# Routing between attention and the experts: one table for the other parts, rows and gates in quarters, unread products of 512 columns

## What was changed

The tables of the other 52 parts become one of 156 columns (`others`: the ids and the two addends of the gates), with the ids' products `in_part * token` made by 24 multiplications of ScalarE instead of one operation of VectorE. The one-hot rows are written in four pieces instead of two, and so are `in_part` and the gates of the other parts. The first gates' last three operations are put behind the reading of the first ids. The unread products have 512 columns instead of 128, one for each step instead of two, and there are blocks of four at attention's end, ahead of and behind the last table, and of one or two in between. The wait for `scales_tabled` is gone, since `tabled` stands for both.

```diff
@@ -721,7 +721,7 @@
     REST = PARTS - SUB
     MAGIC = 1.5 * 2 ** 23
     zeros = sb("zeros", [P, P])
-    later, ones = sb("later", [P, P], F32R), sb("ones", [P, P], F32R)
+    later, ones = sb("later", [P, P], F32R), sb("ones", [P, 512], F32R)
     rank = sb("rank", [P, E])
     kT = sb("kT", [P, MAX_PER_EXPERT])
     rows = sb("rows", [P, P])
@@ -742,20 +742,23 @@
     tokens, needed = sb("tokens", [P, E + 1]), sb("needed", [P, 1])
     in_part = sb("in_part", [P, TILES, PARTS])
     in_row = sb("in_row", [P, TILES, P], F32R)
-    first_numbers, numbers = sb("first_numbers", [P, TILES, SUB], F32R), sb("numbers", [P, TILES, REST], F32R)
-    first_spread, spread = sb("first_spread", [P, TILES, 2, SUB], F32R), sb("spread", [P, TILES, 2, REST], F32R)
+
+    first_numbers, first_spread = sb("first_numbers", [P, TILES, SUB], F32R), sb("first_spread", [P, TILES, 2, SUB], F32R)
+    others = sb("others", [P, TILES, 3, REST], F32R)
     scale_parts = sb("scale_parts", [P, 2, TILES], F32R)
     found, empty = sb("found", [P, PARTS]), sb("empty", [P, PARTS])
-    cnt_ps, tot_ps, first_ps, first_scale_ps, tab_ps, scale_ps = (ctx.enter_context(nc.psum_tensor(n, [P, 512], F32))
-                                                 for n in ("cnt_ps", "tot_ps", "first_ps", "first_scale_ps", "tab_ps", "scale_ps"))
+    cnt_ps, tot_ps, first_ps, first_scale_ps, tab_ps, idle_ps = (ctx.enter_context(nc.psum_tensor(n, [P, 512], F32))
+                                                 for n in ("cnt_ps", "tot_ps", "first_ps", "first_scale_ps", "tab_ps", "idle_ps"))
 
     made, consts, step = sem("made"), sem("route_consts"), sem("route_step")
     shifted, exped, zsel, exped2 = sem("shifted"), sem("exped"), sem("zsel"), sem("exped2")
     hot_ready, counted = sem("hot_ready"), sem("counted")
     row_ready, first_ready, first_tabled = sem("row_ready"), sem("first_ready"), sem("first_tabled")
     first_spread_ready, first_scaled = sem("first_spread_ready"), sem("first_scaled")
-    numbers_ready, tabled = sem("numbers_ready"), sem("tabled")
-    spread_ready, scales_tabled, ids_ready, hi_ready = sem("spread_ready"), sem("scales_tabled"), sem("ids_ready"), sem("hi_ready")
+    part_ready, numbers_ready, spread_ready, tabled = sem("part_ready"), sem("numbers_ready"), sem("spread_ready"), sem("tabled")
+    ids_ready, hi_ready = sem("ids_ready"), sem("hi_ready")
+
+    QUARTER = TILES // 4
 
     at = {}
 
@@ -836,20 +839,20 @@
         link(vec.scalar_tensor_tensor(out=row, in0=part, scalar=-float(P), in1=pos, op0=ALU.mult, op1=ALU.add))
         at["row"] = n[0]
 
-        def rows_of(half):
-            some, shape = slice(half * (TILES // 2), (half + 1) * (TILES // 2)), [P, TILES // 2, P]
+        def rows_of(q):
+            some, shape = slice(q * QUARTER, (q + 1) * QUARTER), [P, QUARTER, P]
             vec.tensor_tensor(in_row[:, some], over(row[:, some], shape), each(rows[:], shape), ALU.is_equal).then_inc(row_ready, 1)
 
-        def spread_over(out, columns):
-
-            shape = [P, TILES, 2, columns.stop - columns.start]
-            return vec.tensor_tensor(out, in_part[:, :, columns].rearrange("p t (o c) -> p t o c", o=1).to_broadcast(shape),
-                                     scale_parts[:].bitcast(F32).rearrange("p i (t o) -> p t i o", o=1).to_broadcast(shape), ALU.mult)
+        def spread_over(out, columns, some):
+
+            shape = [P, some.stop - some.start, 2, columns.stop - columns.start]
+            return vec.tensor_tensor(out, in_part[:, some, columns].rearrange("p t (o c) -> p t o c", o=1).to_broadcast(shape),
+                                     scale_parts[:, :, some].bitcast(F32).rearrange("p i (t o) -> p t i o", o=1).to_broadcast(shape), ALU.mult)
 
         the_first, the_rest = slice(0, SUB), slice(SUB, PARTS)
         vec.tensor_tensor(first_numbers[:], in_part[:, :, the_first], over(token[:], [P, TILES, SUB]), ALU.mult).then_inc(first_ready, 1)
-        for half in range(2):
-            rows_of(half)
+        for q in range(4):
+            rows_of(q)
 
 
         dve.wait_ge(exped, 1)
@@ -859,15 +862,16 @@
         dve.wait_ge(exped2, 1)
         link(vec.scalar_tensor_tensor(out=ssum, in0=en, scalar=1.0, in1=ssum, op0=ALU.add, op1=ALU.mult))
         link(vec.reciprocal(scale, ssum))
-        link(vec.tensor_copy(scale_parts[:, 0], scale))
-        link(vec.tensor_tensor(scale_parts[:, 1], scale, scale_parts[:, 0].bitcast(F32), ALU.subtract))
-        spread_over(first_spread[:], the_first).then_inc(first_spread_ready, 1)
-
         dve.wait_ge(first_tabled, 1)
         vec.tensor_scalar(gather_ids[:, 0:SUB], first_ps[:, 0:SUB], -1.0, 0.0, ALU.add, ALU.max).then_inc(ids_ready, 1)
         vec.tensor_copy(found[:, 0:SUB], first_ps[:, 0:SUB])
-        link(vec.tensor_tensor(in_part[:, :, the_rest], over(part, [P, TILES, REST]), each(parts[:, the_rest], [P, TILES, REST]), ALU.is_equal))
-        vec.tensor_tensor(numbers[:], in_part[:, :, the_rest], over(token[:], [P, TILES, REST]), ALU.mult).then_inc(numbers_ready, 1)
+        link(vec.tensor_copy(scale_parts[:, 0], scale))
+        link(vec.tensor_tensor(scale_parts[:, 1], scale, scale_parts[:, 0].bitcast(F32), ALU.subtract))
+        spread_over(first_spread[:], the_first, slice(0, TILES)).then_inc(first_spread_ready, 1)
+        for q in range(4):
+            some, shape = slice(q * QUARTER, (q + 1) * QUARTER), [P, QUARTER, REST]
+            vec.tensor_tensor(in_part[:, some, the_rest], over(part[:, some], shape), each(parts[:, the_rest], shape),
+                              ALU.is_equal).then_inc(part_ready, 1)
 
 
         vec.tensor_copy(meta[:, 0:E], n_tiles[0:1, :])
@@ -878,7 +882,10 @@
         dve.wait_ge(first_scaled, 1)
         link(vec.tensor_copy(scale_now[:], first_scale_ps[:, 0:SUB]))
         vec.tensor_tensor(scale_now[:], scale_now[:], first_scale_ps[:, SUB:2 * SUB], ALU.add).then_inc(scale_ready, 1)
-        spread_over(spread[:], the_rest).then_inc(spread_ready, 1)
+        for q in range(4):
+            some = slice(q * QUARTER, (q + 1) * QUARTER)
+            dve.wait_ge(part_ready, q + 1)
+            spread_over(others[:, some, 1:], the_rest, some).then_inc(spread_ready, 1)
         for i in range(PIECES[0]):
             cols = slice(i * PIECE, (i + 1) * PIECE)
             dve.wait_ge(hi_ready, i + 1)
@@ -899,9 +906,8 @@
         vec.tensor_scalar(gather_ids[:, the_rest], found[:, the_rest], -1.0, 0.0, ALU.add, ALU.max)
         link(vec.tensor_scalar(empty[:], found[:], 0.0, NO_TOKEN + 1.0, ALU.is_equal, ALU.mult))
         vec.scalar_tensor_tensor(out=scatter_ids[:], in0=found[:], scalar=-1.0, in1=empty[:], op0=ALU.add, op1=ALU.add)
-        dve.wait_ge(scales_tabled, 1)
-        link(vec.tensor_copy(scales[:, the_rest], scale_ps[:, 0:REST]))
-        link(vec.tensor_tensor(scales[:, the_rest], scales[:, the_rest], scale_ps[:, REST:2 * REST], ALU.add))
+        link(vec.tensor_copy(scales[:, the_rest], tab_ps[:, REST:2 * REST]))
+        link(vec.tensor_tensor(scales[:, the_rest], scales[:, the_rest], tab_ps[:, 2 * REST:3 * REST], ALU.add))
 
 
         link(vec.tensor_scalar(left[:], tokens[:, 0:E], -1.0, float(DENSE), ALU.mult, ALU.add))
@@ -947,39 +953,48 @@
 
     @block.tensor
     def _(pe):
-        def stay_warm(steps, products):
+        def stay_warm(products):
+
+            for _ in range(products):
+                pe.matmul(idle_ps[:], ones[:, 0:P], ones[:], start=True, stop=True)
+
+        def follow(steps):
 
             for n in steps:
                 pe.wait_ge(step, n)
-                for _ in range(products):
-                    pe.matmul(first_scale_ps[:, 0:P], ones[:], ones[:], start=True, stop=True)
-
-        def table(out, values, then):
-            for t in range(TILES):
-                ins = pe.matmul(out, in_row[:, t, :], values[:, t], start=(t == 0), stop=(t == TILES - 1))
-            ins.then_inc(then, 1)
+                stay_warm(1)
 
         pe.wait_ge(consts, 1)
-        stay_warm(range(1, at["hot"] + 1), 2)
+        stay_warm(4)
+        follow(range(1, at["hot"] + 1))
         pe.wait_ge(hot_ready, 1)
         flat = hot[:].rearrange("p e t -> p (e t)")
-        pe.matmul(tot_ps[:, 0:TILES * E], ones[:], flat, start=True, stop=True)
+        pe.matmul(tot_ps[:, 0:TILES * E], ones[:, 0:P], flat, start=True, stop=True)
         pe.matmul(cnt_ps[:, 0:TILES * E], later[:], flat, start=True, stop=True).then_inc(counted, 1)
-        stay_warm(range(at["counted"], at["row"]), 2)
-        stay_warm((at["row"],), 16)
+        stay_warm(1)
+        follow(range(at["counted"] + 1, at["row"] + 1))
+        stay_warm(2)
         pe.wait_ge(first_ready, 1)
         for t in range(TILES):
-            if t % (TILES // 2) == 0:
-                pe.wait_ge(row_ready, t // (TILES // 2) + 1)
-            ins = pe.matmul(first_ps[:, 0:SUB], in_row[:, t, :], first_numbers[:, t],
+            if t % QUARTER == 0:
+                pe.wait_ge(row_ready, t // QUARTER + 1)
```

(30 more changed lines are left out.)

## The program it belongs to

```python
x = attn_out.transpose(0, 2, 1, 3).reshape(3072, 384)
# _moe_ref: D = 384, E = 8, F = 1024
logits = x @ w_gate
e_idx = np.argmax(logits, axis=1)
probs = np.exp(logits - logits.max(-1, keepdims=True))
probs /= probs.sum(-1, keepdims=True) + 1e-09
gate_w = probs[np.arange(N), e_idx]
eom = 1.0 / (1.0 + np.exp(-(x @ w_output_gate)))
for e in range(E):
    mask = e_idx == e
    h = np.maximum(x[mask] @ w1[e], 0.0)
    out[mask] = gate_w[mask, None] * eom[mask, e, None] * (h @ w2[e])
# _moe2_ref: w_in 384 x 2048, w_out 2048 x 384
r = np.maximum(out @ w_in, 0.0)
return (r * r) @ w_out
```

## Baseline

| | before |
|---|---|
| median of 3 runs | 923.64 us (922.82 to 927.06) |
| the profiled execution | 920.35 us, span 918.5 us |
| TensorE matmul busy | 882.4 us, 96% of the span |
| VectorE busy | 486.6 us, 53% |
| ScalarE busy | 385.6 us, 42% |
| GpSimd busy | 158.5 us, 17% |
| chain that ended last | PE 93%, DVE 3%, issue 2% |

### Profiler output for the unedited kernel

How to read it: one execution, slowest core, us unless ns; L and a number is a source line. 1 busy time by engine, 2 the same in 40 slices (tenths; PEclk the granted TensorE clock), 3 DMA queues, 4 the chain that set the end, 5 groups by cost and what they waited for, 6 DMA issues and landing times.

```text
span 918.5 us, 26421 instructions
## 1 busy us (share of the span) xinstructions
PE 882.4 (96%) x10836; PEld 812.9 (89%) x10837; DVE 486.6 (53%) x861; ACT 385.6 (42%) x701; POOL 158.5 (17%) x111
## 2 busy tenths in 40 slices
PE   4889999999999999999999999999999999999995
PEld 3789999998989999999999889889899899899895
DVE  5779999999753443244324490550550641631620
ACT  3567777777133343334323570440530530621610
POOL 1000000000264543354335201001001001001000
PEclk9999999999579999999999999999999999999998
DMA  7256666672064646565557501010010010000000
GB/s 290 80 215 245 240 242 242 243 266 63 27 219 143 156 128 125 180 157 134 120 177 191 91 2 59 9 34 26 9 43 17 9 43 26 0 9 27 1 15 20
DMA packets 45181, 99.20 MB, mean 108 GB/s; under 512 B 11904, under 2 KB 32032, under 8 KB 41184
## 3 DMA queue, kind: packets, MB, share of 16 engines
q1 hardware_dynamic: 40240, 86.02, 30.1%
q0 software_dynamic: 3936, 11.60, 4.5%
q10 hardware_dynamic: 976, 1.18, 0.4%
HBM read 83.84 MB, written 14.96 MB: 108 GB/s over the span
## 4 chain that ended last, share of the span: by engine, by line
PE 93%; DVE 3%; issue 2%; POOL 1%; ACT 1%; DMA 1%; POOLq 0%; DVEq 0%; ACTq 0%; SPq 0%
PE y_banks L1281 22%; PE h_banks L1271 22%; PE h_banks L1242 13%; PE y_banks L1255 12%; PE yt L320 5%; PE yt L342 4%; PE sc L262 3%; PE ms L354 3%; PE sc L257 2%; PE ms L282 2%; PE xt_ps L1223 1%; PE ms L294 1%; PE sc L260 1%; PE sc L269 1%; PE first_scale_ps L955 1%
## 5 line engine op out<-in xcount | busy, mean ns | idle before, releaser
L1281 PE MATMUL y_banks<-W,g 128*128 128x384 f32 x1152 | 200.8, 334 | 0.0
L1281 PEld LDWEIGHTS y_banks<-W,g 128*128 128x128 f32 x1152 | 200.0, 188 | 0.5
L1271 PE MATMUL h_banks<-yT,W 128*128 128x512 f32 x864 | 198.9, 392 | 0.8 <-POOL yT L1182 0.8
L1271 PEld LDWEIGHTS h_banks<-yT,W 128*128 128x128 f32 x864 | 162.1, 188 | 36.2 <-issue 1.2
L1346 ACT ACTIVATE relu<-h_banks 128x512 f32<-128x512 f32 x96 | 57.5, 599 | 235.0 <-PE h_banks L1271 228.5
L1242 PE MATMUL h_banks<-xT,W 128*128 128x448 f32 x576 | 119.7, 369 | 1.6 <-DVE xT L1370 1.6
L1255 PE MATMUL y_banks<-h,W 128*128 128x448 f32 x576 | 120.9, 368 | 0.0
L1242 PEld LDWEIGHTS h_banks<-xT,W 128*128 128x128 f32 x576 | 109.5, 190 | 10.4 <-issue 1.8
L1255 PEld LDWEIGHTS y_banks<-h,W 128*128 128x128 f32 x576 | 107.0, 188 | 8.6
L1423 DVE TENSOR_TENSOR relu<-relu 128x512 f32<-128x512 f32 x96 | 66.4, 692 | 66.0 <-ACT g L1350 66.0
L1441 DVE COPY stage<-y_banks 128x384 f32<-128x384 f32 x24 | 13.4, 558 | 163.9 <-PE y_banks L1281 163.9
(11 more groups left out here) (173 smaller groups left out, 1030.9 us busy)
## 6 DMA issues: line engine op xcount, KB each, us to landing
stage<-in_w SPq DMA_DIRECT2D x16, 1536.0 KB, 7.8
V<-in_vs SPq DMA_DIRECT2D x16, 1296.0 KB, 8.0
RK<-in_rkw SPq DMA_DIRECT2D x15, 1160.0 KB, 5.3
y_columns<-y_sb SPq DMA_DIRECT2D x8, 672.0 KB, 3.8
x_rows<-xs SPq DMA_DIRECT2D x32, 144.0 KB, 6.9
yb<-y_columns SPq DMA_DIRECT2D x5, 768.0 KB, 4.4
stage<-in_w_in SPq DMA_DIRECT2D x2, 1536.0 KB, 10.4
stage<-in_w_out SPq DMA_DIRECT2D x2, 1536.0 KB, 10.8
```

Source lines behind the costliest of these rows:

```text
L1271: ins = pe.matmul(h_ps[f % BANKS][:], w_in_of[wp][:, f // NF1, k, f % NF1 * P:(f % NF1 + 1) * P], yT[yp][:, k, :], start=(k == 0 and i == ...
L1281: ins = pe.matmul(y_ps[s % 2][:, 0:X], g[gp][:, f, s * P:(s + 1) * P], w_out_of[wp][:, f, :], start=(f == 0 and i == 0), stop=(f == NF2 - ...
```

## On the chip

Run time stayed within half a per cent, down by 0.48%.

| | before | after |
|---|---|---|
| median of 20 runs | 923.93 us (921.78 to 1089.48) | 919.99 us (916.57 to 924.22) |
| ratio, after to before | | 0.9952, 95% interval 0.9937 to 0.9967 |
| the profiled execution | 920.35 us, span 918.5 us | 920.06 us, span 918.2 us |

A forecast was written before the change was run, and what follows sets the result against it. The prediction took the first gates' table's end plus a fixed 13.3 us chain to bound the first expert's start. Between clock held until the first table (919) and throughout (914.5) it took 6 us less: 917.6 us, range 912.5 to 922.0.

The forecast's parts named there:

- The removed table of 5.2 us does not set the expert's start.: Before the first expert: it waits for its weights' low parts, 13.3 us behind the first gates' table, which stay unchanged.
- Three cases by how long the wide products hold the clock: Attention's end to first expert: clock falls as before, about 922 us; held until first table, 919; held throughout, 914.5.
- The middle case: Clock held until the first table: that table ends near 237.5 us, gates' table at 244.2; 4 to 5 us won, 919.
- The case of a clock that falls early: Clock falls as before: first table starts about 2.4 us earlier, gates' table ends near 247.1, expert 1 to 2 us earlier.
- I take between the two last: 6 us less.: Whole kernel: forecast set between clock held until the first table (919 us) and held throughout (914.5), at 917.6 us.
- a clock held throughout: Wide products hold the clock throughout: GpSimd ends at 255.1 us, 7 us won and 1.8 more inside the expert: 914.5.
- 1.8 us more inside the expert, if the clock is held.: First expert: 1.8 us more won there if the clock holds throughout; first 72 products took 16.41 us, the next 14.60.
- The gates now follow the ids, which costs 1.1 us.: Between first table and first gates' table: the new order, gates behind the ids, costs 1.1 us.
- ScalarE's 24 multiplications, 5 us, fit beside.: ScalarE, beside the tables: 24 small multiplications, an estimated 5 us, fit beside the other work.
- The wide unread products could cost more than they bring.: Way to slower: clock falls anyway, wide products at half clock delay every table, quartered operations cost more; 925.5 us, slower 0.05.

## Afterwards

### Why the prediction was right, with a gain that came out smaller than its centre

The main cause: the first expert starts 4.54 us earlier, counted from VectorE's first operation of the routing (35.50 us instead of 40.04), and the time fell by 0.48% (ratio 0.9952, interval 0.9937 to 0.9967), 4.4 us. Of the 4.54 us, 4.09 are the earlier end of the first gates' table (21.60 us instead of 25.69). Most of the gain comes from the unread products (their results go nowhere) ahead of the first table, of 512 columns instead of 128 and one for each step instead of two: with these alone changed in the kernel before, the expert started 3.65 us earlier and the kernel took 0.9935 of the time (0.9913 to 0.9956). They do two things. The queue ahead of the first table is shorter, and TensorE's clock stays full up to that table: with the whole change but 128 columns in each unread product, the clock fell early and the start came 2.0 us later, so 2.55 of the 4.54 us were left. With the merged table alone the expert started 0.67 us earlier. The two changes add up to 4.32 of 4.54 us. No run has the rows in quarters alone; the first table starts at 11.8 us with them and at 12.6 without.

Point by point:

- *The removed table of 5.2 us does not set the expert's start.* Right for the kernel before, and the step on which the forecast depended. Behind the first gates' table runs a chain that no table is part of: VectorE's sums, spreads and three weight pieces, then GpSimd's low part of 6.7 us. The forecast took its length as fixed, 13.3 us before; it was 13.4 after (248.50 to 261.91 us). The merged table alone freed only what TensorE was late behind GpSimd. When GpSimd's operation was halved in the changed kernel, the expert started 1.25 us earlier, so it was what ended the wait. A removal's worth depends on what stands beside it, though: with the new blocks of unread products in place, splitting the table again put the start back by 3.5 us, as TensorE then ended last.
- *Three cases by how long the wide products hold the clock; the middle one, the clock held until the first table, gave 4 to 5 us and 919 us.* The middle case is what happened, with 919.99 us. The granted clock was 1.00 until the first table was done and 0.72 in the microsecond behind it; the forecast had the gates' table ending 21.5 us into the stretch (244.2 us), and it ended at 21.6. The case of a clock that falls early was mis-sized. It had the first table start 2.4 us earlier, the gates' table end near 247.1 us (24.4 us into the stretch) and the expert start 1 to 2 us earlier. With 128 instead of 512 columns in the unread products the clock fell 3 to 4 us into the stretch, and yet the first table started 3.5 us earlier, the gates' table ended at 23.45 us and the expert started 2.55 us earlier.
- *"I take between the two last: 6 us less."* This is the term of the forecast that was mis-sized: 4.5 us in the stretch, 4.4 in the time. A gain within 0.5% had been given a chance of 0.33 against 0.62 for a larger one; the measured 0.48% lies in the less likely class, and its interval, 0.33 to 0.63%, reaches into both. The weight given to a clock held throughout was too much: with the whole change, and in every experiment that had the wide products, the clock fell in or just behind the first table, 24 products of 4 columns each, and was at 0.50 all through the gates' table. The Trainium skill, in "TensorE: Matmul & The Clock Gate", section "What's actually happening", states that the window over which the chip judges activity runs freely, so that the point of a transition depends on where the work falls in it. The traces agree as far as they go: in four kernels whose code is the same up to the gates' table the clock was lost at different points, and the first table took 3.34 us in two of them and 3.95 and 3.98 us in the two others.
- *1.8 us more inside the expert, if the clock is held.* Nothing of it came: 16.43 us for the first 72 products, against 16.41. The clock was back at 259.5 us, while TensorE waited 2.8 us for GpSimd, and was lost 0.6 us into the products.
- *The gates now follow the ids, which costs 1.1 us.* The gap is there, 1.16 us on TensorE from the end of the first table to the start of the gates' (none before), but the order is to blame for little of it. The reciprocal from which the gates are made ended at 242.16 us and the spread gates at 243.12, 0.96 later; in the old order that takes 0.82 (237.79 to 238.61 us before), so by the lines the order cost 0.14 us; no run has the rest of the change with the old order. In the kernel without the eight unread products around the last table, where the clock fell inside the first table (3.95 us), it cost 0.7: the gates were spread at 240.72 us, and the reciprocal had ended at 239.21. With the first table at full clock VectorE's scalar chain ends no earlier than the table, whatever the order. With the clock fallen, the reciprocal is long done and the order does cost the 1.1 us (gap from 17.0 to 18.1 us with unread products of 128 columns).
- *ScalarE's 24 multiplications, 5 us, fit beside.* They took 5.60 us and ended at 249.15 us, when VectorE had just begun to spread the others' gates (248.77 to 251.73). They held up nothing in the chain that ended last.
- *The wide unread products could cost more than they bring.* They did not. Without the eight around the last table, the stretch from the gates' table to the first product stayed as it was, 13.9 us: they delay the transposed tokens by 2.1 us, which is hidden behind GpSimd. Inside the expert the kernel without them was slower, 17.60 us for the first 72 products instead of 16.43.

Two things stay open. The first is the sum of the parts behind the expert's start. By the end of the first 72 products the whole change is 4.52 us ahead of the kernel before (51.93 us instead of 56.45), the wide unread products alone only 2.76, and the merged table alone 0.14 behind, so there the two make 2.62 of 4.52 us. These products took 16.42 to 16.65 us in the three kernels with the eight wide unread products around the last table and 16.76 to 17.60 in the four other changed ones, but 16.41 in the kernel before, which has none of the eight; what sets their time is not shown.

The second is that times and traces do not match part by part. The merged table alone was 0.26% faster (interval 0.06 to 0.46%), where its trace shows a start 0.67 us earlier, 0.07%. The wide unread products alone were 0.65% faster (0.44 to 0.87%), where 3.65 us are 0.39%, and the two together would be more than the whole change's 0.48%. From the expert's first product to the end of the span the eight profiles take 655.8 us (before and after alike) to 661.2, so a single run's time cannot confirm a stretch of one or two us.

### What to carry to other kernels

Before pricing a removed piece of work, look for every condition of the instruction that waits: here a weight operation of GpSimd, which ended only 1.0 us before TensorE's transposed tokens were ready and stood in no row of the chain of waits, was next in line, and made 5.2 us of removed products worth 0.7. Products whose results go nowhere can pay where they hold the clock ahead of a critical operation, and fewer of them shorten the queue in front of it; here the held clock was lost in or just behind the first table of four-column products. Compare two traces from a common event close to the change, not from the span's start.

### What the runs showed of the hardware that was not expected

A long busy stretch did not bring the clock back here. In the kernel before, from 225 to 266 us, TensorE was busy for 39.05 of 41 us, at a granted clock of 0.50:

```profile
225.00:266.00 41.00, 39.05 (x173) 37.48 (x173) 26.36 (x65) 11.64 (x16) 13.92 (x6) 0.50 0.29 87
```

Up to 262.7 us these were products of 4 to 192 columns, and the clock came back only in the expert's of 448. With the whole change it came back at 259.5 us, behind a table of 156 columns and four products of 512, as the engine finished the transposes that followed; without the eight products it stayed at 0.50 until 265 us. And with the whole change it was then lost, at 263 us, with the engine busy on products of 448 columns, after it had idled.

The attention, the same code in every kernel, ended 4.24 us apart in the two profiles; the clock dipped longer in the later one. The difference arose by 70 us, where the same group of products (`yt`, 44 of them) starts at 66.43 us before and at 70.65 after. Between 36 and 68 us, before and then after:

```profile
36.00:68.00 32.00, 27.61 (x1002) 26.31 (x1004) 25.66 (x50) 20.32 (x47) 0.00 (x0) 0.95 0.46 163
```

```profile
36.00:68.00 32.00, 26.19 (x801) 24.75 (x803) 21.05 (x45) 16.53 (x37) 0.00 (x0) 0.84 0.41 149
```

In the eight profiles of this study the routing's first operation starts between 222.66 and 226.90 us. That scatter is nearly as large as the whole gain.
